# Chunked gated attention: scores and carried products on four 64x64 tiles of TensorE, from dense queries and keys

**Profiler page.** One profiled execution on the slowest core, in us unless ns is written; L12 is line 12 of the kernel. 1 busy time (PEld: TensorE's weight loads), 2 busy tenths in 40 slices (PEclk: granted clock), 3 DMA queues, 4 the chain that ended last, 5 costly groups with the idle time before them and its releaser, 6 DMA issues.

```text
span 265.2 us, 7937 instructions
## 1 busy us (share of the span) xinstructions
PE 242.5 (91%) x3256; PEld 201.2 (76%) x3256; DVE 182.6 (69%) x459; ACT 111.9 (42%) x201; POOL 68.1 (26%) x98
## 2 busy tenths in 40 slices
PE   0357999899999999998999989999999999999995
PEld 0336998789989899887589345765677779999995
DVE  7982888688887988798277223647998856554450
ACT  4554265567584837543160023634600024344431
POOL 8322134344243517196203213310000000000000
PEclk9999999999999999999999999999999999999999
DMA  4957889886998868205999999940000002222222
GB/s 114 344 187 237 297 284 338 294 291 206 322 311 296 298 206 270 76 2 154 416 425 418 423 413 463 381 181 0 2 0 0 0 2 74 99 77 99 77 100 75
DMA packets 16675, 54.72 MB, mean 206 GB/s; under 512 B 3232, under 2 KB 6720, under 8 KB 15488
## 3 DMA queue, kind: packets, MB, share of 16 engines
q1 hardware_dynamic: 15440, 52.26, 54.4%
q10 hardware_dynamic: 1200, 1.97, 2.2%
HBM read 49.99 MB, written 4.23 MB: 204 GB/s over the span
## 4 chain that ended last, share of the span: by engine, by line
PE 80%; DVE 14%; issue 2%; ACT 2%; DMA 1%; POOL 0%; SPq 0%; DVEq 0%; POOLq 0%
PE ps L1012 68%; PE ps L1228 4%; PE ps L1102 3%; DVE attn L779 2%; PE ps L1108 2%; DVE attn L762 2%; DVE attn L791 1%; PE ps L1234 1%; DMA xTreg<-ig 1%; ACT freg L638 1%; DVE attn L792 1%; DVE xTreg L735 1%; DVE xTreg L733 1%; DVE xTreg L722 1%; DVE xTreg L727 1%
## 5 line engine op out<-in xcount | busy, mean ns | idle before, releaser
L1012 PE MATMUL ps<-attn 128*64 128x41 f32 (+3 forms) x2016 | 88.7, 248 | 3.2 <-POOL attn L519 1.5
L1012 PEld LDWEIGHTS ps<-attn 128*64 128x64 f32 (+1 forms) x2016 | 80.6, 136 | 10.9 <-DVE attn L762 4.3
L519 POOL TENSOR_TENSOR attn<-attn 128x160 f32<-128x160 f32 x48 | 24.8, 537 | 59.9 <-issue 46.2
L779 DVE SCALAR_TENSOR_TENSOR attn<-attn,small,ps 128x41 f32<-128x41 f32 x176 | 31.3, 249 | 2.2 <-PE ps L1012 2.1
L621 ACT ACTIVATE attn<-ps 128x512 f32<-128x512 f32 x24 | 14.3, 597 | 39.2 <-PE ps L1012 39.1
L1012 PE MATMUL ps<-Whr,Phr 128*128 128x320 f32 x96 | 30.0, 313 | 0.0
L1012 PE MATMUL ps<-Whr,Plr 128*128 128x320 f32 x96 | 29.7, 309 | 0.0
L1012 PE MATMUL ps<-Wlr,Phr 128*128 128x320 f32 x96 | 29.7, 309 | 0.0
L1012 PE MATMUL ps<-woreg,tlow 128*128 128x320 f32 x96 | 26.3, 433 | 0.0
L1012 PEld LDWEIGHTS ps<-woreg,tlow 128*128 128x128 f32 x96 | 18.1, 190 | 7.8 <-issue 0.5
L981 DVE TENSOR_TENSOR Plr<-tail,Phr 128x512 fp32r<-128x512 f32 x20 | 13.8, 690 | 13.0 <-ACT Phr L687 13.0
(11 more groups left out here) (166 smaller groups left out, 358.1 us busy)
## 6 DMA issues: line engine op xcount, KB each, us to landing
attn<-kk SPq DMA_DIRECT2D x24, 580.0 KB, 5.0
front<-w SPq DMA_DIRECT2D x10, 512.0 KB, 6.1
tail<-w SPq DMA_DIRECT2D x10, 512.0 KB, 8.5
xTreg<-w SPq DMA_DIRECT2D x4, 1280.0 KB, 13.8
xreg<-og SPq DMA_DIRECT2D x4, 960.0 KB, 8.2
xreg<-w SPq DMA_DIRECT2D x3, 1280.0 KB, 11.9
front<-wab SPq DMA_DIRECT2D x1, 3840.0 KB, 15.6
out<-tlow SPq DMA_DIRECT2D x24, 160.0 KB, 1.8
```

The lines of the kernel that those rows point to most:

```text
L519: last = g.tensor_tensor(ksb[n % 2][:, c, 0:HU * D].rearrange("r (h e) -> r h e", h=HU), knb[n % NK][:, c], last_col[:, c].unsqueeze(2).to ...
L779: last = v.scalar_tensor_tensor(out=C[:, cc + 1, p], in0=C[:, cc, p], scalar=dcy[:, 2 * u + p, cc:cc + 1], in1=pUv[:, p, c, 0:VW], op0=ALU ...
L1012: return t_.matmul(o_, l_, r_, start=start, stop=stop)
```

**Old kernel.**

| | before |
|---|---|
| median of 3 runs | 268.24 us (267.77 to 270.08) |
| the profiled execution | 267.02 us |
| its span in the trace | 265.2 us |
| PE busy / weight loads | 242.5 us / 201.2 us |
| DVE / ACT / POOL busy | 182.6 / 111.9 / 68.1 us |
| DMA | 54.72 MB |

**Task.**

```python
B, H, S, D = 4, 8, 768, 40
for t in range(S):
    m_new = np.maximum(f_gate[:, :, t] + m, i_gate[:, :, t])
    f_stab = np.exp(f_gate[:, :, t] + m - m_new)
    i_stab = np.exp(i_gate[:, :, t] - m_new)
    m = m_new
    C = f_stab[:, :, None, None] * C + i_stab[:, :, None, None] * np.einsum('bhd,bhe->bhde', vt, kt)
    n = f_stab[:, :, None] * n + i_stab[:, :, None] * kt
    h_tilde = np.einsum('bhde,bhe->bhd', C, qt)
    denom = np.maximum(np.abs(np.einsum('bhd,bhd->bh', n, qt)[:, :, None]), 1.0)
    y[:, :, t] = 1.0 / (1.0 + np.exp(-o_gate[:, :, t])) * h_tilde / denom
x = softmax_over_tokens_and_slots_moe(y)      # 8 experts, 32 slots, model width 320
out = (x @ w_a) * (x @ w_b) @ w_out           # 3072 tokens, 320 -> 1536 -> 320
```

**Patch.** Queries and keys of a block come in one buffer, feature-major and dense, without the zero-padded copy; two heads still lie on partitions 0 to 39 and 64 to 103. A score matmul takes the 40 rows of one head and 64 columns, and its results of the lower and the upper rows go to two different PSUM banks, which `weights` reads through one strided view. A carried product takes 40 rows too. The heads are reordered on the host for it. Tokens-major keys and values have a buffer of their own. The exponents get one PSUM bank in place of two, scores and carried products two each. In TensorE's loop `scores` of the next block now stands ahead of `carried`, and one `turn` is made in each block, behind `carried`. The product of gate and state (`x_out`, on VectorE) moves to GpSimd (`product`). On ScalarE, tanh and scaling of the gate are put in two different blocks, and the issue of a query load moves to the end of the block.

```diff
@@ buffers @@
-        qb = [view(take(4 * CB * L), 4 * CB * L).rearrange("r (h p t) -> r h p t", p=2, h=2) for _ in range(NQ)]
-        kkb = [view(take(KF + KT + VD), KF + KT + VD) for _ in range(NK)]
+        QW = 2 * CB * L
+        qkb = [view(take(2 * QW), 2 * QW).rearrange("r (k p t) -> r k p t", k=2, p=2) for _ in range(NQ)]
+        qb, kb = [x[:, 0] for x in qkb], [x[:, 1] for x in qkb]
+        kvb = [view(take(KT + VD), KT + VD) for _ in range(NK)]
@@ PSUM @@
-        psE, psS, psY, psX, psU, psT = ps[0:2], ps[2], ps[4], ps[5], ps[6], [ps[7], ps[3]]
+        psE, psU = (ctx.enter_context(nc.psum_tensor(f"ps{i}", [128, 512], F32)) for i in range(2))
+        psS, psX = (ctx.enter_context(nc.psum_tensor(n, [128, 1024], F32)) for n in ("ps23", "ps45"))
+        psY, psT = (ctx.enter_context(nc.psum_tensor(f"ps{i}", [128, 512], F32)) for i in (6, 7))
+        pSv = psS[:, :].rearrange("q (r n) -> q r n", r=2)[:, :, 0:256].rearrange("q r (i n) -> q i r n", i=2)
@@ GpSimd @@
+            def product(u):
+
+                pool.wait_ge(gate_done, u + 1)
+                x = xtok[:, u // 2, :, 80 * (u % 2):80 * (u % 2) + 80].rearrange("r c (p d) -> r p c d", p=2)
+                for p in range(2):
+                    last = g.tensor_tensor(x[:, p], x[:, p], Tb[u % 2][:, p, :, 0:D], ALU.mult)
+                last.then_inc(x_sb, 1)
...
                 if n >= 4 and n % NBLK == 1:
                     gate(n // NBLK - 1)
+                if n >= 5 and n % NBLK == 2:
+                    product(n // NBLK - 1)
@@ VectorE @@
-                v.tensor_tensor(Wb[n % 2].rearrange("r c h t -> r (c h t)"), psS[:], Eb[n % 2], ALU.mult).then_inc(w_sb, 1)
+                v.tensor_tensor(Wb[n % 2].rearrange("q i (r p) t -> q i r (p t)", r=2), pSv,
+                                Eb[n % 2].rearrange("q (i r n) -> q i r n", i=2, r=2), ALU.mult).then_inc(w_sb, 1)
...
-                elif n % NBLK == 0 and 1 <= n // NBLK < NU - 1:
-                    x_out(n // NBLK - 1)
@@ TensorE @@
-                if n >= 2:
-                    pe.wait_ge(e_sb, n - 1)
+                if n >= 1:
+                    pe.wait_ge(e_sb, n)
...
-                            o_ = psS[64 * par:64 * par + 64, 256 * i + 128 * p:256 * i + 128 * p + 128]
-                            last = mm(o_.rearrange("r (h t) -> r h t", h=2), kb[n % NK][:, p, ts], qb[n % NQ][:, :, p, ts])
+                            for r in range(2):
+                                rows = slice(64 * r, 64 * r + D)
+                                col = 512 * r + (2 * i + p) * L
+                                last = mm(psS[64 * par:64 * par + 64, col:col + L], kb[n % NQ][rows, p, ts], qb[n % NQ][rows, p, ts])
...
-                        for hp in range(2):
-                            last = mm(pXv[64 * hp:64 * hp + 64, p, c, 0:VW], qb[n % NQ][:, hp, p, c * L:(c + 1) * L], Cb[u % 2][:, blk * CB + c, p])
+                        for r in range(2):
+                            hp, rows = r ^ p, slice(64 * r, 64 * r + D)
+                            last = mm(pXv[64 * hp:64 * hp + 64, p, c, 0:VW], qb[n % NQ][rows, p, c * L:(c + 1) * L], Cb[u % 2][rows, blk * CB + c, p])
...
                 inner(n)
-                carried(n)
                 if n + 1 < NB:
                     scores(n + 1)
+                carried(n)
+                if n >= 5:
+                    turn(n - 5)
+                if n + 1 < NB:
                     updates(n + 1)
                 if n + 2 < NB:
                     exponents(n + 2)
-                if n >= 5 and n % 2:
-                    turn(n - 5)
-                    turn(n - 4)
```

More of the change, by code:

```diff
@@ L119, in build @@
         NK = 4
-        ATT = 19200
+        ATT = 18560
         SM = 336
@@ L251, in build @@
         Wh, Wl = (w[:, :].rearrange("r (k n) -> r k n", k=4) for w in (Whr, Wlr))
-        ps = [ctx.enter_context(nc.psum_tensor(f"ps{i}", [128, 512], F32)) for i in range(8)]
-        psE, psS, psY, psX, psU, psT = ps[0:2], ps[2], ps[4], ps[5], ps[6], [ps[7], ps[3]]
-        pXv, pYv, pUv = (t[:, 0:2 * CB * VN].rearrange("r (p c e) -> r p c e", p=2, c=CB) for t in (psX, psY, psU))
+        psE, psU = (ctx.enter_context(nc.psum_tensor(f"ps{i}", [128, 512], F32)) for i in range(2))
+        psS, psX = (ctx.enter_context(nc.psum_tensor(n, [128, 1024], F32)) for n in ("ps23", "ps45"))
+        psY, psT = (ctx.enter_context(nc.psum_tensor(f"ps{i}", [128, 512], F32)) for i in (6, 7))
+        ps = [psE, psU, psS[:, 0:512], psS[:, 512:1024], psX[:, 0:512], psX[:, 512:1024], psY, psT]
+        pYv, pUv = (t[:, 0:2 * CB * VN].rearrange("r (p c e) -> r p c e", p=2, c=CB) for t in (psY, psU))
+        pXv = psX[:, :].rearrange("r (p n) -> r p n", p=2)[:, :, 0:CB * VN].rearrange("r p (c e) -> r p c e", c=CB)
+        pSv = psS[:, :].rearrange("q (r n) -> q r n", r=2)[:, :, 0:256].rearrange("q r (i n) -> q i r n", i=2)
         scr_b = nc.dram_tensor("scratch_b", [HEADS, 3, S], BF16).ap()
@@ L483, in _ @@
             g = nc.gpsimd
[L486 to L489, removed]
+            for r in range(NV):
+                g.memset(vb[r][:].rearrange("r a n -> r (a n)"), 0.0).then_inc(zeroed, 1)
             for r in range(2):
@@ L547, in _ @@
             pool.wait_ge(t_sb, NB)
-            pool.wait_ge(x_sb, NU)
+            pool.wait_ge(x_sb, NU - 1)
+            pool.wait_ge(x_end, 1)
             pool.wait_ge(last_sb, 2)
@@ L592, in _, with gates, half_tanh @@
             exponent_rows(s.copy, 0).then_inc(rows_done, 1)
+            def gates(u):
+                return xtok[:, u // 2, :, 80 * (u % 2):80 * (u % 2) + 80]
+            def half_tanh(u):
+                act.wait_ge(ld_og[u // 2], 16)
+                x = gates(u)
+                s.activation(x, x, ACT.Tanh, scale=0.5).then_inc(tanh_done, 1)
             def sigmoid(u):
-                act.wait_ge(ld_og[u // 2], 16)
-                x = xtok[:, u // 2, :, 80 * (u % 2):80 * (u % 2) + 80]
-                s.activation(x, x, ACT.Tanh, scale=0.5).then_inc(tanh_done, 1)
                 act.wait_ge(tanh_done, u + 1)
+                x = gates(u)
                 s.activation(x, x, ACT.Copy, scale=0.5, bias=0.5).then_inc(sig_done, 1)
@@ L609, in _ @@
             for u in range(2):
+                half_tanh(u)
                 sigmoid(u)
@@ L620, in _ @@
                     act.wait_ge(ks_sb, n - 1)
-                s.activation(Eb[n % 2], psE[n % 2][:], ACT.Exp).then_inc(e_sb, 1)
-                if 2 <= n < NB - 2:
-                    load_upper(n + 2)
+                s.activation(Eb[n % 2], psE[:], ACT.Exp).then_inc(e_sb, 1)
                 spread(n)
                 if n >= 4 and n % NBLK == 1 and n // NBLK + 1 < NU:
+                    half_tanh(n // NBLK + 1)
+                if n >= 4 and n % NBLK == 2 and n // NBLK + 1 < NU:
                     sigmoid(n // NBLK + 1)
-                if n >= 7 and n % 2:
-                    xT_evac(n - 7)
+                if n >= 6:
                     xT_evac(n - 6)
+                if 1 <= n < NB - 3:
+                    load_upper(n + 3)
             for m in (*range(NB - 6, NB - 3), NB - 2):
@@ L747, in _ @@
             v_.wait_ge(eG_t, 1)
-            src = psT[0][:, 0:NC * HEADS].rearrange("r (c u h) -> r c u h", c=NC, h=2)
+            src = psT[:, 0:NC * HEADS].rearrange("r (c u a p) -> r c u a p", c=NC, a=2, p=2)
             for hp in range(2):
-                last = v.tensor_copy(eGt[64 * hp:64 * hp + 64], src[64 * hp:64 * hp + 64, :, :, hp])
+                half = slice(64 * hp, 64 * hp + 64)
+                for p in range(2):
+                    last = v.tensor_copy(eGt[half].rearrange("r c (u p) -> r c u p", p=2)[:, :, :, p], src[half, :, :, hp ^ p, p])
             last.then_inc(eGt_done, 1)
@@ L1090, in turn @@
                 u, blk = m // NBLK, m % NBLK
-                if u < NU - 1 or blk == NBLK - 1:
+                if u < NU - 1:
                     pe.wait_ge(x_sb, u + 1)
+                elif blk == NBLK - 1:
+                    pe.wait_ge(x_end, 1)
                 else:
@@ L1096, in turn @@
                     pe.wait_ge(eGt_done, 1)
-                elif NB - 4 <= m < NB - 2:
+                elif m <= NB - 5:
+                    pe.wait_ge(xT_sb, m)
+                elif m <= NB - 3:
+                    pe.wait_ge(w_sb, NB)
+                elif m == NB - 2:
                     pe.wait_ge(e_sb, NB)
-                elif m >= 2:
-                    pe.wait_ge(xT_sb, m - 3 if m >= NB - 2 else m - 1)
+                else:
+                    pe.wait_ge(xT_sb, NB - 4)
                 for c in range(CB):
@@ L1115, in _ @@
                 for half in range(2):
-                    last = mm(psT[0][64 * half:64 * half + 64, c * HEADS:(c + 1) * HEADS], eG[:, c * L:(c + 1) * L], ident[0:HEADS, 0:HEADS])
+                    last = mm(psT[64 * half:64 * half + 64, c * HEADS:(c + 1) * HEADS], eG[:, c * L:(c + 1) * L], ident[0:HEADS, 0:HEADS])
             last.then_inc(eG_t, 1)
-            keep_clock(psT[1], WARM // 2)
```

(24 more changed lines are left out.)

67 lines of the change are left out of this document (28 added, 39 removed).

**Effect.** The edit cost 1.5% of the run time.

| | before | changed |
|---|---|---|
| median | 268.18 us | 271.38 us (270.24 to 274.14, 4 runs) |
| ratio, 95% interval | 1 | 1.0152 [1.0088, 1.0216] |
| profiled execution / its span | 267.02 / 265.2 us | 274.14 / 272.3 us |
| last `weights` of the attention starts | 119.0 us | 126.5 us |
| span behind that | 146.2 us | 145.8 us |

The change makes the kernel 1.5% slower. All of it lies in the attention; the layers behind take as long as before. The profiled execution is the longest of the four of the changed kernel, so its losses are a little above the typical one.

What follows compares the result with a forecast made beforehand. The prediction took TensorE to bound the steady attention: blocks going from 4.08 to about 3.6 us save 7 us over 15 blocks, the GpSimd product about 1 us, in sum 8 us, to 260 us, range 253 to 269.

Steps and rivals of the forecast that it cites:

- The tiles: Scores and carried products on TensorE: four tiles side by side cut 1.85 us to about 1.0 us per block.
- The loop: Attention block: scores ahead of carried products close a loop of inner, scores, carried, gather, weights, 3.6 us.
- So the block goes from 4.08 to about 3.6: Steady attention: each block falls from 4.08 to about 3.6 us, 7 us over the window's 15 blocks.
- The product on GpSimd: Early attention blocks, where VectorE is behind: moving 1253 ns per unit off VectorE saves about 1 us.
- The other side: Attention records cost about 34 ns however small, TensorE gains nothing, loop 4.3 us per block: 271 us; slower by over 1% 0.12.

Runs made afterwards that it cites:

- the gapless kernel: The changed kernel with the third and fourth batch's gate loads at the start and the ten 512 KB weight loads behind the attention: 271.41 us, ratio 1.0121 [1.0048, 1.0195].

**Why the prediction was wrong.**

The forecast was 260 us, from 268; measured were 271.38 us, 1.52% slower (interval 0.88% to 2.16%).

**The tiles: right, a little too high.** It said that the four 64x64 tiles would stream side by side and take 0.85 us of TensorE's time off a block, of 1.85 us that it counted by estimate for scores and carried products together. A score record fell from 68 to 24 ns, with twice as many of them, and a record of the carried products from 34 to 22 ns. The two groups went from 2.17 to 1.47 us a block, and a block of TensorE's work from 4.08 us to 3.39 us, turn included, when nothing held it: about 0.7 us less.

**The loop: right in kind, its price too low.** It said that scores ahead of the carried products close a loop through gather and weights, of 3.6 us. The loop measures 3.78 us: 2.00 us of TensorE where it had 1.7, and 1.78 us of VectorE with the hand-overs where it had 1.87. Over the 15 blocks that it counted, of 24, that is 2.7 us. The loop was, though, counted as the new floor and not as a cost of the change that could be left out. The old kernel with the new order alone took 278.4 us, 3.7% more. The new kernel with the old order was level with the kernel before (ratio 1.0004 [0.9946, 1.0063]), and its undisturbed blocks took 3.31 us. So the order took back 0.39 us a block (3.39 to 3.78) of the 0.69 us that the tiles gave.

**The step that failed: "So the block goes from 4.08 to about 3.6".** It went on from one undisturbed block to all of them, and had no term for the time that TensorE waits for its own instructions. That wait is the main cause of the slower result. By the counts in the trace TensorE's instructions come by DMA in pages of 256 (16 KB, one packet). The change adds 16 matmul records and 16 weight loads to a block and makes the block shorter, so a page lasts 4.4 us in the median in place of 5.7. Fetching one takes 2.6 us plus its wait behind the data transfers, 2.0 us in the median and up to 5.0. Where that is too long, TensorE stands still with no semaphore to wait for: five times between 36 and 112 us, 7.1 us together, always exactly at the end of a page, against once (1.08 us) before. The packet that ended the longest of these gaps, 3.0 us, started at 76.97 us, just as a 960 KB load landed (76.93). From 78.7 us, within that gap, the clock was at the 1.2 GHz level for 10 us. With the weight and gate loads taken out of the attention and nothing else changed, the gaps went, nearly all blocks took 3.78 us, and the attention ended 11.3 us earlier than in the changed kernel, 3.8 us earlier than before the change. That is the gain as the loop and the start left it, and 11.3 us is what turned it into a loss of 7.5 us in the profiled execution, the longest of the four. The whole time of the kernel without these loads in the attention was 271.41 us, as the layers behind now waited some 7 us for their weights. With the ten weight loads alone moved behind the attention the changed kernel took 268.2 us in place of 271.4; on the kernel before, the same move brought nothing that can be measured (ratio 0.9969 [0.9926, 1.0011]).

**The start.** The prediction had no term here either. The first two steps took 11.3 us in place of 8.1. The trace first notes TensorE's full clock at 34.4 us in place of 23.4, and the pace agrees: 97 records in 5.06 us from 26.0 us on, 52 ns each, where later 78 take 2.00 us, 26 ns each. The matmuls of the exponents agree too: 421 ns up to 32 us, 273 ns from 36 us on. Why the clock came late is not settled. The stretch of matmuls ahead of block 0 got shorter (the first scores take 1.1 us and not 2.0), but the old tiles with the new order, whose first scores are as long as before, had the full clock at 29.0 us and a first step of 6.87 us, and the changed kernel's own TensorE program without the big loads had it at 29.9 us. Seven dummy transposes more brought the full clock to 27.4 us and the first step from 6.70 to 5.45 us, but not the time, 273.2 us: page gaps stood behind. The queries and keys, no longer held by the zeroing of their buffers, also delayed the gates' landing by 1.25 us; holding them brought the first `weights` 1.3 us forward, and again the time did not follow (272.9 us).

**The product on GpSimd: right in size, not in place.** About 1 us was said, in the early blocks, where VectorE is behind. In the attention without gaps, putting the product back on VectorE made the last `weights` 1.0 us later, by about 0.25 us in one block of each unit all along.

**The other side.** The strongest way to a slower kernel was given as 271 us, which is the measured time, but by a mechanism that didn't happen: records that cost 34 ns however small. They cost 22 to 24 ns. The time agreed by chance. (That sum had 0.15 us for the hand-overs where the main one had 0.3; with 0.3 it gives 4.5 us a block, which the new order on the old tiles did take, 4.49 us.)

What stays open. Why a page's packet waits 1 us in one case and 5 us in another is known only in part: in two kernels the longest wait, 5.0 us, ended within 0.1 us of the landing of a 960 KB load, but for most packets the transfer ahead was not looked up. The attention has its own loads of keys, queries and values, and with the old order four gaps stood beside those alone. In the first step of the gapless kernel (6.41 us) the late clock and the start's own waits are not told apart. A kernel with fewer TensorE instructions for the same tiles was not tried.

With the old order, the gate arrays loaded first, seven dummy transposes, the later gates in small pieces and the first experts' weights behind the attention, two loads under way, the new tiles took 262.2 us, ratio 0.9833 [0.9794, 0.9872] to the kernel before: 1.7% faster than it, and so faster than the changed kernel, whose ratio is 1.0152. What each of these edits gives there was not taken apart.

**What to carry to other kernels.**

Smaller tiles make a short stretch shorter by raising the number of instructions, and an engine that eats 256 of them in about 4 us needs them delivered by DMA beside the data: look for idle time of the engine that no semaphore explains, and count the instructions up to it. When the order of the work is changed together with its tiles, try each alone; here the new order cost 3.7% on the old tiles and took back more than half of the tiles' gain on the new ones. Before moving bulk loads under a busy engine "for free", ask whether that engine's own instructions then come late; in these traces bulk loads did no such harm where instructions are few and long (pages of 11 to 13 us, behind the attention).

**What the runs showed of the hardware that was not expected.**

- All gaps over 0.5 us between matmuls without a semaphore, in all the attention stretches, stood 193 instructions past a multiple of 256 of TensorE's stream (195 in a few cases). The packet of a page started 1.0 us (no bulk load in the attention) to 2.4 us after the crossing in the median, took about 1.1 us, and its first instruction ran 1.2 to 1.7 us behind its end.
- No more than one page was in hand: in each of the gaps the packet of the very next page had started only 2.2 to 3.2 us before TensorE ran on.
- Four 64x64 tiles of 40 rows: 22 ns per record of 41 columns and 24 ns per record of 64 columns, against 34 ns for 41 columns on two tiles of 128 rows.
- In two kernels a packet waited 5.0 us and started within 0.1 us of the landing of a 960 KB load (76.97 and 76.93 us, 74.12 and 74.19 us).
- All four page gaps of 2.8 to 3.0 us (between matmul starts) were followed by 3.4 to 10.2 us at the 1.2 GHz level. Of the shorter ones three were, those of 1.0, 2.0 and 2.4 us, for 3.4 us each; the others were not.
